# Windowed attention in front of two feed-forwards: 232 keys per query block in place of 256, and three copies moved from ScalarE to VectorE

### What does this kernel compute?

```python
def _attn_ref(q, k, v, n_global, n_local):        # q, k, v: 2 x 8 x 768 x 64 f32; n_global 8, n_local 96
    scores = scale * np.matmul(q, k.transpose(0, 1, 3, 2))
    rel = pos[:, None] - pos[None, :]
    is_global = pos[None, :] < int(n_global)
    is_local = (rel >= 0) & (rel < int(n_local))
    keep = is_global | is_local
    dist = np.where(is_global & ~is_local, float(n_local), np.abs(rel))
    scores = np.where(keep, scores - slopes * dist, -1e9)
    a = np.exp(scores - np.max(scores, axis=-1, keepdims=True))
    return np.matmul(a / (np.sum(a, axis=-1, keepdims=True) + 1e-09), v)
...
x = attention output as 1536 tokens x 512
x = rational gate of (x @ w_in) @ w_out           # 512 -> 2048 -> 512
return (layer norm of (h * softmax(h)), h = x @ w2_in) @ w2_out   # 512 -> 1024 -> 512
```

### Which lines change?

The span of a block that is not the first of its sequence becomes 232 keys, in the order 96 keys of the block before, 128 own keys, 8 global keys. The host's layout stays the same: the score matmul reads keys from 96 columns ahead of the own block to 8 beyond it, where the next block's copy of the globals lies, and for the last block 8 more columns are loaded (one more small transfer for each pair and batch). The values need another order of rows in SBUF, so that their load becomes five transfers in place of one. The two transposes of a span now overlap: columns 0 to 127, of whose result the first 104 rows are used, and 104 to 231. Bias, shift, exp and the scaling by GpSimd work on 232 columns. One step of the set-up on VectorE becomes two. The high parts of the steps 5, 17 and 29 are copied by VectorE at the end of a pair of steps, and their low parts are made one pair later, between the shifts and the copy of that pair.

```diff
@@ -28,9 +28,13 @@
 PAIRS = H // 2
 BLOCKS = S // P
 GLOBALS = 8
-WIN = 2 * P
-MAX_LOCAL = P - GLOBALS + 1
-KW = P + (BLOCKS - 1) * WIN
+BACK = 96
+OWN_END = BACK + P
+WIN = OWN_END + GLOBALS
+LEFT_KEYS = WIN - P
+MAX_LOCAL = BACK + 1
+PACK = 2 * P
+KW = P + (BLOCKS - 1) * PACK
 T = B * S
 DM = H * D
 KT = DM // P
...
@@ -99,7 +103,7 @@
     w += 4 * KB
     probs = [at(f"probs{i}", [P, 2, WIN], F32, w + i * SLICE) for i in range(PB)]
     w += PB * SLICE
-    probs_t = [at(f"probs_t{i}", [P, 2, 2 * WIN], F32, B_LO + 16 * KB + i * 2 * SLICE) for i in range(TB)]
+    probs_t = [at(f"probs_t{i}", [P, 2, 2 * PACK], F32, B_LO + 16 * KB + i * 2 * SLICE) for i in range(TB)]
     w = WORK + 22 * KB
     NB = WIN + P
     dist = at("dist", [P, NB], F32, w); w += 4 * NB
@@ -111,7 +115,7 @@
     rel = at("rel", [P, NB], F32, w); w += 4 * NB
     assert w <= WORK + 28 * KB
     warm = at("warm", [P, P], F32, B_LO + 16 * KB)
-    keyno = at("keyno", [P, 2, GLOBALS], F32, B_LO)
+    keyno = at("keyno", [P, GLOBALS], F32, B_LO)
 
     small = at("small", [P, 160], F32, WORK + 28 * KB + 512)
     flag = at("flag", [P, 8], I32, WORK + 28 * KB + 512 + 640)
...
@@ -273,11 +277,14 @@
     PER_HALF = HEADS // (PAIRS * B * 2)
     HALF = S // 2
     Q_COLS = (slice(0, HALF), slice(HALF, S))
-    K_COLS = (slice(0, P + 2 * WIN), slice(P + 2 * WIN, KW))
+    KEYS_END = [P] + [P + n * PACK + GLOBALS for n in range(1, BLOCKS)]
+    K_COLS = (slice(0, KEYS_END[2]), slice(KEYS_END[2], KW))
+    LAST_GLOBALS, FIRST_GLOBALS = slice(KW, KW + GLOBALS), slice(P, P + GLOBALS)
+    QK_STEP, V_STEP = (32, 48), 80
     AHEAD, SCORES_AHEAD, SUMS_AHEAD = 6, 8, 4
     FIRST_SCORES = 2
     DONE_B0 = HEADS - BLOCKS
-    SETUP_STEPS, STEPS_PER_PAIR = 4, 2
+    SETUP_STEPS, STEPS_PER_PAIR = 5, 2
     WARM_UP = 7
     LAG = 4
     TAIL = HEADS - BLOCKS
@@ -301,6 +308,8 @@
         return u // 4 * 2 + u % 2 + 1
 
     OUTS = PAIRS * 2
+    HIGH_ON_DVE = tuple(m for m in range(2, DONE_B0 - 3, 3) if batch_of(m) == 0 and m // PER_HALF % 2)
+    HIGH_DVE_AT = {m + (3 if m % 2 else 2): m for m in HIGH_ON_DVE}
     RAW_AT = {m + (3 if m % 2 else 2): m for m in range(2, DONE_B0 - 3, 3) if batch_of(m)}
 
     def out_columns(n):
@@ -309,6 +318,10 @@
         first = batch_of(n) * S + half * HALF
         return pr, slice(first, first + HALF)
 
+    def keys_of(n):
+
+        return slice(0, WIN) if n % BLOCKS else slice(BACK, OWN_END)
+
     def windowed(eng):
 
         eng.wait_ge(flag_ready, 1)
@@ -324,17 +337,24 @@
             for half in halves:
                 for dst, src, part in ((q_sb, q_t, Q_COLS[half]), (k_sb, k_win, K_COLS[half])):
                     sp.dma_start(dst[b][:, part], src[b, pair_no][:, part]).then_inc(qk_loaded[b][half], 16)
+                if half:
+                    sp.dma_start(k_sb[b][:, LAST_GLOBALS], k_win[b, pair_no][:, FIRST_GLOBALS]).then_inc(qk_loaded[b][1], 16)
 
         def load_first_qk():
 
             for part, loaded in ((slice(0, 2), first_loaded), (slice(2, 3), qk_loaded[0][0])):
                 q_part = slice(part.start * P, part.stop * P)
-                k_part = slice(max(WIN * part.start - P, 0), WIN * part.stop - P)
+                k_part = slice(KEYS_END[part.start - 1] if part.start else 0, KEYS_END[part.stop - 1])
                 sp.dma_start(q_sb[0][:, q_part], q_t[0, 0][:, q_part]).then_inc(loaded, 16)
                 sp.dma_start(k_sb[0][:, k_part], k_win[0, 0][:, k_part]).then_inc(loaded, 16)
 
         def load_v(b, pair_no):
-            sp.dma_start(v_sb[b][:], v_win[b, pair_no]).then_inc(v_loaded[b], 16)
+            src, own, left = v_win[b, pair_no], slice(1, BLOCKS), slice(BLOCKS, 2 * BLOCKS - 1)
+            sp.dma_start(v_sb[b][:, 0], src[:, 0]).then_inc(v_loaded[b], 16)
+            sp.dma_start(v_sb[b][0:P - GLOBALS, own], src[GLOBALS:P, own]).then_inc(v_loaded[b], 16)
+            sp.dma_start(v_sb[b][P - GLOBALS:P, own], src[0:GLOBALS, left]).then_inc(v_loaded[b], 16)
+            sp.dma_start(v_sb[b][0:BACK, left], src[P - BACK:P, left]).then_inc(v_loaded[b], 16)
+            sp.dma_start(v_sb[b][BACK:LEFT_KEYS, left], src[0:GLOBALS, own]).then_inc(v_loaded[b], 16)
 
         load_first_qk()
         load_qk(1, 0)
...
@@ -426,15 +446,15 @@
         pool.affine_select(out=ident[:], in_=ident[:], compare_op=ALU.not_equal, fill=1.0, base=0,
                            pattern=[[-1, P]], channel_multiplier=1).then_inc(pool_const, 1)
 
-        pool.iota(rel[:, 0:WIN], pattern=[[-1, WIN]], base=P, channel_multiplier=1,
+        pool.iota(rel[:, 0:WIN], pattern=[[-1, WIN]], base=BACK, channel_multiplier=1,
                   allow_small_or_imprecise_dtypes=True).then_inc(pool_const, 1)
         pool.iota(rel[:, WIN:NB], pattern=[[-1, P]], base=0, channel_multiplier=1,
                   allow_small_or_imprecise_dtypes=True).then_inc(pool_const, 1)
 
-        pool.iota(keyno[:], pattern=[[0, 2], [1, GLOBALS]], base=0, channel_multiplier=0,
+        pool.iota(keyno[:], pattern=[[1, GLOBALS]], base=0, channel_multiplier=0,
                   allow_small_or_imprecise_dtypes=True).then_inc(pool_const, 1)
         pool.wait_ge(pool_const, 4)
-        pool.affine_select(out=rel[:, 0:WIN], in_=rel[:, 0:WIN], compare_op=ALU.is_ge, fill=BIG, base=P,
+        pool.affine_select(out=rel[:, 0:WIN], in_=rel[:, 0:WIN], compare_op=ALU.is_ge, fill=BIG, base=BACK,
                            pattern=[[-1, WIN]], channel_multiplier=1).then_inc(pool_const, 1)
         pool.affine_select(out=rel[:, WIN:NB], in_=rel[:, WIN:NB], compare_op=ALU.is_ge, fill=BIG, base=0,
                            pattern=[[-1, P]], channel_multiplier=1).then_inc(pool_const, 1)
...
@@ -478,10 +498,10 @@
         pool.wait_ge(dve_const, N_DVE_CONST)
         with pool.If(take == 1):
             for n in range(HEADS):
-                pbuf, lo = n % PB, 0 if n % BLOCKS else P
+                pbuf, keys = n % PB, keys_of(n)
                 pool.wait_ge(dve_step, n // 2 * STEPS_PER_PAIR + SETUP_STEPS + 2)
                 for h in range(2):
-                    pv, j = probs[pbuf][:, h, lo:WIN], n % 2 * 2 + h
+                    pv, j = probs[pbuf][:, h, keys], n % 2 * 2 + h
                     pool.tensor_scalar(pv, pv, prec[n // 2 % (PB // 2)][:, j:j + 1], 1.0, ALU.mult, ALU.mult).then_inc(probs_ready, 1)
                 if n == CAST_AT:
                     cast_w_in()
@@ -561,6 +581,7 @@
         act.dma_start(counts_raw[:], counts).then_inc(counts_loaded, 16)
         for dst, src, part in ((q_sb, q_t, Q_COLS[1]), (k_sb, k_win, K_COLS[1])):
             act.dma_start(dst[0][:, part], src[0, 0][:, part]).then_inc(qk_loaded[0][1], 16)
+        act.dma_start(k_sb[0][:, LAST_GLOBALS], k_win[0, 0][:, FIRST_GLOBALS]).then_inc(qk_loaded[0][1], 16)
         with nc.allow_non_contiguous_dma("coefficients"):
             act.dma_start(coef, coefs).then_inc(coefs_loaded, 16)
         act.preload_act_table_set("natural_log_exp_and_others")
@@ -572,19 +593,19 @@
 
         def attend_exp(n, h):
 
-            par, pbuf, lo = n % 2, n % PB, 0 if n % BLOCKS else P
+            par, pbuf, keys = n % 2, n % PB, keys_of(n)
             act.wait_ge(shifted_ready, 2 * n + h + 1)
             if h == 0 and n >= PB:
                 act.wait_ge(turned_ready, n - PB + 1)
             j = par * 2 + h
-            act.activation(probs[pbuf][:, h, lo:WIN], negs[n % NB_NEGS][h][:, lo:WIN], ACT.Exp, scale=-1.0,
+            act.activation(probs[pbuf][:, h, keys], negs[n % NB_NEGS][h][:, keys], ACT.Exp, scale=-1.0,
                            bias=negmax[n % NB_NEGS][:, h:h + 1], accum_out=psums[n // 2 % (PB // 2)][:, j:j + 1]).then_inc(exp_ready, 1)
 
         def attend_copy(n):
 
             lo = 0 if n % BLOCKS else P
             act.wait_ge(turned_ready, n + 2)
-            src = banks(4, 1)[:, lo:2 * WIN].rearrange("p (c q) -> p c q", q=D)
+            src = banks(4, 1)[:, lo:2 * PACK].rearrange("p (c q) -> p c q", q=D)
             dst = probs_t[n // 2 % TB][:].rearrange("p u (c q) -> p (u c) q", q=P)[:, lo // D:, 0:D]
             act.activation(dst, src, ACT.Copy).then_inc(turned_copied_act, 1)
 
@@ -610,7 +631,7 @@
 
             k = n + AHEAD
             for m in outs_at(n):
-                if batch_of(m) == 0:
+                if batch_of(m) == 0 and m not in HIGH_ON_DVE:
                     attend_out(m)
             for h in range(2):
                 attend_exp(k, h)
@@ -923,9 +944,10 @@
         dve.wait_ge(dve_step, 1)
         dve.tensor_tensor(dist[:], dist[:], rel[:], ALU.max).then_inc(dve_step, 1)
         dve.wait_ge(dve_step, 3)
-        of_globals = dist[:].rearrange("p (n c) -> p n c", c=P)[:, 0:3:2, 0:GLOBALS]
-        dve.scalar_tensor_tensor(of_globals, keyno[:], nl_col, of_globals, ALU.max, ALU.min).then_inc(dve_step, 1)
-        dve.wait_ge(dve_step, 4)
+        for globals_at in (slice(OWN_END, WIN), slice(WIN, WIN + GLOBALS)):
+            of_globals = dist[:, globals_at]
```

(62 more changed lines are left out.)

### What does the profiler show before the change?

One profiled execution on the slowest core, in us unless ns is written; L12 is line 12 of the kernel. 1 busy time (PEld: TensorE's weight loads), 2 busy tenths in 40 slices (PEclk: granted clock), 3 DMA queues, 4 the chain that ended last, 5 costly groups with the idle time before them and its releaser, 6 DMA issues.

```text
span 471.7 us, 7456 instructions
## 1 busy us (share of the span) xinstructions
PE 462.5 (98%) x2734; PEld 379.0 (80%) x2734; DVE 396.4 (84%) x725; ACT 288.1 (61%) x503; POOL 92.2 (20%) x159
## 2 busy tenths in 40 slices
PE   7899999999999999999999999999999999999997
PEld 5677778778888888888888888888888888888887
DVE  6899988999999979898889899998678889775770
ACT  6999997656666666455555655554355645654451
POOL 5989960000000000000000000000193043010100
PEclk9999999999999999999999999999999999999999
DMA  8999865000000000000022422330500000011011
GB/s 309 352 339 333 308 240 181 1 0 1 0 1 0 0 1 1 1 0 0 2 89 90 152 93 89 106 110 31 179 0 24 22 23 25 0 46 44 1 44 46
DMA packets 13718, 38.78 MB, mean 82 GB/s; under 512 B 1776, under 2 KB 4464, under 8 KB 12528
## 3 DMA queue, kind: packets, MB, share of 16 engines
q1 hardware_dynamic: 11808, 32.45, 18.9%
q0 software_dynamic: 1296, 5.24, 3.8%
q10 hardware_dynamic: 576, 0.60, 0.4%
HBM read 35.13 MB, written 3.15 MB: 81 GB/s over the span
## 4 chain that ended last, share of the span: by engine, by line
PE 84%; DVE 8%; ACT 6%; issue 1%; DMA 1%; DVEq 0%
PE ps L1556 8%; PE ps L1557 8%; PE ps L1555 8%; PE ps L1485 8%; PE ps L1486 8%; PE ps L1487 8%; ACT probs L580 5%; PE ps L1620 4%; PE ps L1622 4%; PE ps L1621 4%; PE ps L1630 3%; PE ps L1628 3%; PE ps L1629 3%; PE ps L1602 2%; PE ps L1448 2%; PE ps L1429 2%
## 5 line engine op out<-in xcount | busy, mean ns | idle before, releaser
L1485 PE MATMUL ps<-tok_hi,bank_a_hi 128*128 128x512 f32 x192 | 75.2, 392 | 0.8 <-DVE poly L1102 0.6
L1555 PE MATMUL ps<-gate_hi,bank_b_hi 128*128 128x512 f32 x192 | 74.8, 390 | 0.2 <-issue 0.2
L1486 PE MATMUL ps<-tok_lo,bank_a_hi 128*128 128x512 f32 x192 | 74.7, 389 | 0.0
L1487 PE MATMUL ps<-tok_hi,bank_a_lo 128*128 128x512 f32 x192 | 74.7, 389 | 0.0
L1557 PE MATMUL ps<-gate_hi,bank_b_lo 128*128 128x512 f32 x192 | 74.7, 389 | 0.0
L1556 PE MATMUL ps<-gate_lo,bank_b_hi 128*128 128x512 f32 x192 | 74.7, 389 | 0.0
L655 ACT ACTIVATE quad<-ps 128x1024 f32<-128x1024 f32 x23 | 23.7, 1029 | 51.2 <-DVE rest L1116 51.2
L580 ACT ACTIVATE probs<-negs,small 128x256 f32<-128x256 f32 (+1 forms) x96 | 46.0, 489 | 0.5 <-DVE small L951 0.4
L485 POOL TENSOR_SCALAR probs<-probs,small 128x256 f32<-128x256 f32 (+1 forms) x96 | 43.8, 474 | 10.1 <-DVE small L962 9.9
L1485 PEld LDWEIGHTS ps<-tok_hi,bank_a_hi 128*128 128x128 f32 x192 | 36.1, 188 | 9.5 <-DVE poly L1102 1.4
L658 ACT ACTIVATE absh<-ps,small 128x1024 f32<-128x1024 f32 x23 | 25.7, 1116 | 29.1 <-PE ps L1557 29.1
(11 more groups left out here) (174 smaller groups left out, 1016.4 us busy)
## 6 DMA issues: line engine op xcount, KB each, us to landing
v_sb<-in_v_win SPq DMA_DIRECT2D x8, 704.0 KB, 5.9
bank_a_raw<-in_w_in SPq DMA_DIRECT2D x4, 1024.0 KB, 8.2
bank_b_raw<-in_w_out SPq DMA_DIRECT2D x4, 1024.0 KB, 7.0
out_dram<-out_sb SPq DMA_DIRECT2D x11, 256.0 KB, 2.0
q_sb<-in_q_t SPq DMA_DIRECT2D x14, 192.0 KB, 4.6
k_sb<-in_k_win SPq DMA_DIRECT2D x7, 384.0 KB, 6.8
k_sb<-in_k_win SPq DMA_DIRECT2D x7, 320.0 KB, 4.8
bank_a_raw<-in_w_in SPq DMA_DIRECT2D x8, 256.0 KB, 2.7
```

The source lines that it names most:

```text
L1485: pe.matmul(banks(bank, 1), bank_a_hi[:, f, ws], x_hi, start=(k == 0), stop=False)
L1486: pe.matmul(banks(bank, 1), bank_a_hi[:, f, ws], x_lo, start=False, stop=False)
L1487: mm = pe.matmul(banks(bank, 1), bank_a_lo[:, f, ws], x_hi, start=False, stop=(k == KT - 1))
L1555: pe.matmul(banks(4 + k, 1), bank_b_hi[:, f, ws], g_hi, start=first, stop=False)
```

### What were the times without the change?

| | before |
|---|---|
| median of 3 runs | 474.04 us |
| the profiled execution | 473.91 us |
| its span | 471.7 us |
| granted TensorE clock | 1.000 |
| PE busy | 462.5 us (98%) |
| DVE busy | 396.4 us (84%) |
| ACT busy | 288.1 us (61%) |
| POOL busy | 92.2 us (20%) |

### What was predicted before the run?

No single engine was taken to bound the windowed attention, so the smallest saving of ScalarE, VectorE and TensorE counts: 1.6 us of TensorE's 2.0 us off 474.04 us, forecast 472.4 us, range 471.2 to 474.0.

### What happened to the run time?

Slower: a run takes 2.0% more time than it did.

The changed kernel takes 483.77 us (median of 5 runs, 482.60 to 484.98) against 474.04 us; the ratio is 1.0197, 95% interval 1.0184 to 1.0211. It is slower by 9.7 us. The profiled execution took 482.89 us, its span is 481.1 us, and busy times hardly moved: PE 465.6 us (462.5 before), DVE 397.8 (396.4), ACT 288.6 (288.1), POOL 89.5 (92.2). One of the four runs of the fifth experiment was slow, 492.10 us with a granted clock of 0.983, and is left out of its figures.

The account below looks back on a forecast made before the run.

Parts of the forecast that it names:

- late values as the way to the slower side: Windowed attention: five value transfers issued in turn could stall TensorE 0.5 us or more per reload, 475.5 us; slower 0.09.
- An exp: ScalarE in the attention: 24 columns fewer save about 20 ns on each of 80 wide exps, 1.6 us.
- a shift: VectorE in the attention: 80 shifts lose 24 columns each at an estimated 1 ns a column, 1.9 us saved.
- the high part on VectorE: Attention: three copies leave ScalarE, saving it 1.4 us, and cost VectorE 0.55 us each, 1.65 us.
- The score matmuls: TensorE in the attention: 160 wide records with 9.4% fewer columns save about 2.0 us if time goes by columns.
- The sum of the compute terms: Attention: the smallest saving among ScalarE, VectorE and TensorE counts; 1.6 us of TensorE's 2.0 us was counted as gain.
- that VectorE would hold the others back: Attention: VectorE, left nearly no saving and 0.33 us idle in 10, holds back part of the others' gains.

Follow-up runs that it names:

- the fifth experiment: The kernel before with only its value load cut by partitions into rows 0 to 119 and 120 to 127: 484.65 us, ratio 1.0216.

### Why was the prediction wrong?

The prediction was 472.4 us (471.2 to 474.0), a gain; the kernel took 483.77 us against 474.04 us, ratio 1.0197 (1.0184 to 1.0211).

**The main cause.** The values of each sequence used to be loaded by one transfer over all 128 partitions. The change loads them by five, of which one still covers 128 partitions, one 120, one 96 and two 8. The rows of the last four took longer: a value row of 2560 B took a median of 175 ns, where a 2560 B row of a 128-partition transfer took 102 ns. The DMA engines were nearly full already (a share of 0.86 to 0.99 from 20 to 50 us), so that keys and values landed late, and TensorE waited for them: in the changed kernel its two queues together waited 11.6 us for values, none before, and 9.6 us for keys, 2.0 before. The proof is in the kernel before: with only its value load cut into partitions 0 to 95 and 96 to 127, same bytes and same rows of 5632 B, it took 483.24 us against 475.12 us (ratio 1.0208, 1.0148 to 1.0269), and the row went from 215 to 380 ns. The slower value rows were 8.7 of the 19.4 us of DMA time that this cut added; the rest fell on untouched loads (an 8192 B row of the weights went from a mean of 342 to 412 ns). Cut at 120, it took 484.65 us against 474.01 us. The other way round, with the single value transfer put back, which leaves the value rows in the wrong order at the same shapes, the changed kernel took 471.69 us against 475.12 us (ratio 0.9941, 0.9920 to 0.9962).

**The step that failed: the value load was taken as a matter of issues and landing times, at the old speed of a packet.** The prediction did name late values as the way to the slower side, because five issues come one after the other, and priced it at 475.5 us; the forecast itself put the load at nothing. It cost about 12 us (ratio 1.0197 with the five transfers, 0.9941 with one). Place right, mechanism and size wrong. Three issues with as many packets (15,120 against 15,048 in the queue), but each over all 128 partitions and with the value rows in their old order, took 472.79 us, ratio 0.9954 (0.9937 to 0.9971), no loss against the kernel before; in the kernel before, two issues with a cut at partition 96 took 483.24 us. What the fourth and the fifth issue cost beside that is not separated. The profile before gave the warning that counts: from 30 to 40 us the DMA engines were busy 0.86 of the time while the compute engines stood at 9.6 to 9.9 us of 10. In a queue that full the loss of speed became waits, and not only for the tile whose load was cut: TensorE waited for keys too, whose loads had hardly changed but whose longest landing went from 9.1 to 14.6 us.

The Trainium skill bears on this in two places. "DMA: Bandwidth & Descriptors", section "Why a DMA increments its semaphore by 16 and not by 1", says that a transfer is spread over the largest number of engines up to 16 that divides the slowest dimension of source and destination, here the partition count, and that each engine closes its share with a write to the semaphore; that makes 15 engines for 120 partitions, 16 for 96 and 8 for 8. The trace agrees with these counts: with the cut at 120 the queue had 11,864 packets against 11,808, 56 more over eight loads, 7 for each, which is 15 + 8 - 16 closing packets, and all 56 are packets of 4 B. With the cut at 96 it had 128 more, 16 for each load, so both parts ran on 16 engines and were slow all the same: too few engines are not the cause there. "SBUF — State Buffer", section "Can I just issue two DMAs to hit both halves?", says that only one transfer over all 128 partitions reaches all 16 DMA ports of SBUF. That is a possible reason for the slow rows; no run here shows which port a packet went to, so the slow row is shown and its reason is open.

**Steps that held.** The compute engines gave about what was counted. An exp went from 508 to 483 ns (both from 10 to 75 us) and a shift from 411 to 388 ns (1 ns for each of the 24 columns, as counted), and the high part on VectorE took 555 ns. The score matmuls gave less than by their columns: in the changed kernel with one value transfer 136 records filled 17.5 us, against 18.8 us for 136 before, so 7% and not 9.4%, or 1.5 us over 160 records where 2.0 us were counted. The sum of the compute terms had been a gain of 1.6 us; with one value transfer in place of five, so without the reordering, the kernel gained 0.6% (0.4 to 0.8%), 1.8 to 3.8 us of 475.1.

**A step that missed in detail: that VectorE would hold the others back.** With one value transfer and the three copies on VectorE, TensorE was busy 9.98 us or more in each stretch of 10 us from 20 to 50 us: it became the limit. With the copies back on ScalarE as well, ScalarE was full from 20 to 40 us and TensorE at 9.6 us there, and the kernel took 472.98 us (ratio 0.9967, 0.9954 to 0.9980) against 0.9941 (0.9920 to 0.9962). So the move seems to help, by about a quarter of a per cent, but the intervals overlap a little and it is not shown. It was not the cause of the loss: with the copies back on ScalarE and the five transfers kept, the kernel still took 482.32 us, ratio 1.0132 (1.0090 to 1.0174).

**Open.** The changed kernel waited until part of its attention ran at a lower clock (below). What that made is not separated, but it is small: a granted clock of 0.83 over 10 us is at most 1.7 us of TensorE's work in the profiled execution, and the kernel before with the cut at 96 lost 8.1 us with a granted clock of 1.000 in its profile. A load that brings the rows into the new order with transfers of all 128 partitions was not tried.

### What carries over to other kernels?

Before a load is cut into pieces, look at the DMA share of the stretch and at the partitions of each piece: here cutting the load of the changed kernel by columns, with all 128 partitions in every piece, cost about 1 us by the medians (472.79 us against 471.69, with intervals that overlap), and cutting that of the kernel before by partitions cost 8 to 11 us with the same bytes. Where the DMA engines are over 0.85 busy beside full compute engines, price a load by the time of its packets, not by its bytes or issues, and look also at the other tiles of the same queue. A reordering of rows in SBUF may be better paid in the layout of the source; that was not tried here.

### What did the runs show of the hardware that was not expected?

A packet of 5632 B took 215 ns (median) in a transfer of 128 partitions, and 380 ns both in the pair of 96 and 32 and in the pair of 120 and 8. 28% more packets in the queue (15,120 against 11,808), with all value transfers over 128 partitions, raised its time only from 89.2 to 95.7 us; one per cent more (11,936), with the cut at 96, raised it to 108.6 us. Less than half of that rise is in the value rows; other loads of the queue slowed beside them.

TensorE's clock fell once in the changed kernel. From 60 to 70 us its granted clock is 0.83, so it ran part of the stretch at 1.2 of 2.4 GHz, and 1.00 in the other stretches. The timeline of TensorE, with the wait before each line in brackets:

```profile
60.66 1.10 PE L1484 MATMUL ps<-probs_t,v_sb 104*64 104x128 f32 x16
...
64.29 0.66 PE L1446 MATMUL ps<-k_sb,q_sb 64*128 64x232 f32 x4 [1.57 <-DMA k_sb<-in_k_win]
64.89 1.93 PE L1484 MATMUL ps<-probs_t,v_sb 104*64 104x128 f32 x16
```

After a wait for keys of 1.57 us, the 16 records of the value matmuls took 1.93 us, where the same 16 had taken 1.10 us four microseconds before.
